# Operands of the block inverse in two buffers, one for each chunk of a tile, on 32 rows, and a tile of its own for the next k

**Profiler page.** The page is one execution under the profiler, slowest core; times in us unless marked ns, Lnnn a source line. Parts: engine busy times, 40 slices in busy tenths (PEclk is TensorE's granted clock), DMA queues, the critical chain, the costliest instruction groups (busy, mean ns, idle before and its releaser), DMA issues.

```text
span 936.3 us, 20917 instructions
## 1 busy us (share of the span) xinstructions
PE 841.8 (90%) x9148; PEld 714.3 (76%) x9148; DVE 426.7 (46%) x641; ACT 265.6 (28%) x464; POOL 281.0 (30%) x392
## 2 busy tenths in 40 slices
PE   1215599988999899989999999999999999999998
PEld 1215478867888788878888888887888989898988
DVE  5935465573656366646545534434413232323231
ACT  2111253223223322332233234542222222221221
POOL 3146898821960187018600000820000000000000
PEclk9857799999999999999999999999999999999999
DMA  6975583246323642263223153012010202010000
GB/s 163 223 154 120 137 184 99 85 111 153 98 65 75 160 101 67 71 160 81 65 64 92 36 133 96 1 51 68 1 68 1 68 1 68 1 67 1 34 1 35
DMA packets 130828, 76.28 MB, mean 81 GB/s; under 512 B 96816, under 2 KB 112688, under 8 KB 130736
## 3 DMA queue, kind: packets, MB, share of 16 engines
q1 hardware_dynamic: 128480, 73.89, 31.7%
q10 hardware_dynamic: 2256, 1.05, 0.4%
HBM read 53.18 MB, written 20.45 MB: 79 GB/s over the span
## 4 chain that ended last, share of the span: by engine, by line
PE 78%; SPq 8%; DMA 6%; DVE 4%; issue 2%; ACT 1%; ACTq 0%; DVEq 0%
PE psum L73 23%; PE psum L75 22%; PE psum L74 22%; PE psum L690 3%; DMA dram_f<-sol_f 2%; PE psum L624 2%; SPq L343 2%; PE psum L697 2%; SPq L389 2%; PE psum L651 1%; PE psum L676 1%; PE psum L662 1%; SPq L338 1%; PE psum L636 1%; SPq L379 1%
## 5 line engine op out<-in xcount | busy, mean ns | idle before, releaser
L990 DVE TENSOR_TENSOR sq<-relu 128x512 f32<-128x512 f32 x96 | 77.6, 809 | 156.4 <-ACT relu L1126 156.2
L75 PE MATMUL psum<-x_lo,wb 128*128 128x512 f32 x324 | 126.1, 389 | 0.0
L74 PE MATMUL psum<-x_hi,wb 128*128 128x512 f32 x324 | 126.1, 389 | 0.0
L73 PE MATMUL psum<-x_hi,wb 128*128 128x512 f32 x324 | 126.0, 389 | 0.0
L73 PE MATMUL psum<-x_hi,win 128*128 128x512 f32 x288 | 117.4, 408 | 9.5 <-DVE x_lo L979 8.4
L1126 ACT ACTIVATE relu<-psum 128x512 f32<-128x512 f32 x96 | 57.3, 597 | 217.5 <-PE psum L75 217.5
L106 POOL TENSOR_TENSOR sol_tmp<-sol_b,sol_f 128x31 f32<-128x31 f32 (+15 forms) x155 | 90.9, 587 | 89.2 <-DMA sol_b<-dram_b 77.4
L73 PE MATMUL psum<-sq_hi,wout 128*128 128x512 f32 x288 | 114.3, 397 | 1.0 <-DVE sq_lo L995 1.0
L75 PE MATMUL psum<-x_lo,win 128*128 128x512 f32 x288 | 114.1, 396 | 0.0
L74 PE MATMUL psum<-x_hi,win 128*128 128x512 f32 x288 | 114.0, 396 | 0.0
L75 PE MATMUL psum<-sq_lo,wout 128*128 128x512 f32 x288 | 112.5, 391 | 0.0
(11 more groups left out here) (99 smaller groups left out, 1215.8 us busy)
## 6 DMA issues: line engine op xcount, KB each, us to landing
kz<-in_kT SPq DMA_DIRECT2D x40, 192.0 KB, 3.6
v_t<-in_vn SPq DMA_DIRECT2D x12, 384.0 KB, 4.1
qa<-in_qT SPq DMA_DIRECT2D x24, 192.0 KB, 3.9
nz<-in_kn SPq DMA_DIRECT2D x24, 192.0 KB
x2T<-x SPq DMA_DIRECT2D x6, 768.0 KB, 4.2
x_raw<-x2T SPq DMA_DIRECT2D x6, 768.0 KB, 4.5
out_dram<-o_t SPq DMA_DIRECT2D x24, 192.0 KB, 1.9
raw_wb<-in_w SPq DMA_DIRECT2D x18, 192.0 KB, 4.6
```

The lines of the kernel that those rows point to most:

```text
L73: nc.tensor.matmul(out, lhs_hi, rhs_hi, start=first, stop=False)
L74: nc.tensor.matmul(out, lhs_lo, rhs_hi, start=False, stop=False)
L75: return nc.tensor.matmul(out, lhs_hi, rhs_lo, start=False, stop=last)
L990: nc.vector.tensor_tensor(d.sq[:], d.relu[:], d.relu[:], ALU.mult).then_inc(s.sq_ready, 1)
```

**Starting point.**

- median of 3 runs: 937.59 us (935.25 to 943.99)
- the profiled execution: 938.16 us, span 936.3 us
- PE busy: 841.8 us (90%)
- PE busy, 0 to 108 us: 32.45 us
- PE busy, 108 to 560 us (first layer, attention between): 436.90 us
- PE busy, 560 to 936 us (second layer): 372.42 us
- granted TensorE clock, 0 to 108 / 108 to 220 / 220 to 330 / from 330: 0.76 / 0.96 / 0.98 / 1.00
- idle PE before X (L651), time and releaser: 44.9 us: 29.6 DVE cg_first, 7.8 issue, 7.4 DMA f
- idle PE before the Gram products (L609): 27.2 us: DMA kz_first 16.3, DMA kz 10.9

**Reference program.**

```python
for t in range(S):
    kt, vt, bt = (k_n[:, :, t], v[:, :, t], beta[:, :, t, None])
    y[:, :, t] = einsum('bhd,bhde->bhe', q[:, :, t], state)
    v_old = einsum('bhde,bhd->bhe', state, kt)
    state = state + bt * einsum('bhd,bhe->bhde', kt, vt - v_old)
x = y as (tokens, 384)                      # 3072 tokens
h = maximum(x @ w_in, 0); x = (h * h) @ w_out          # 384 -> 2048 -> 384
h = maximum(maximum(x @ w1, x @ w2), x @ w3); out = h @ w_out2   # 384 -> 768 -> 384
```

**Modification.**

`fz`, `f1` and `ob` get two buffers, one for each chunk of a tile. `fz` and `f1` no longer hold zero halves: the X and G products read 32 rows of both operands instead of 128. The G products of the even chunk and the X products of the odd chunk are issued in turn in one block. The loads of both chunks' merge operands are issued together (`load_inverse`) at the end of a cycle. k for the Gram products has its own tile `kg`; `kz` holds k of the scan alone.

```diff
@@ -124,10 +124,10 @@
     acts = {"relu": ([P, TT], F32, 1), "sq": ([P, TT], F32, 1), "sq_hi": ([P, TT], F32R, NH), "sq_lo": ([P, TT], F32R, NH)}
     lent = {"x2": ([P, KD, TT], F32, 1)}
     scan = {
-        "kz": ([P, PAIRS, CH], F32, 1), "qa": ([P, 2, PAIRS, CH], F32, 1), "nz": ([P, 2, PAIRS, HD], F32, 1),
+        "kz": ([P, PAIRS, CH], F32, 1), "kg": ([P, PAIRS, CH], F32, 1), "qa": ([P, 2, PAIRS, CH], F32, 1), "nz": ([P, 2, PAIRS, HD], F32, 1),
         "sw": ([P, 2 * WIDE + CH - HD], F32, 1), "v_t": ([P, WIDE], F32, 1), "d_t": ([P, WIDE], F32, 1),
-        "fz": ([P, 2, PAIRS, CH], F32, 1), "f1": ([P, 2, PAIRS, HALF], F32, 1), "xt": ([P, PAIRS, HALF], F32, 1),
-        "ob": ([P, PAIRS, HALF], F32, 1), "cg": ([P, PAIRS, CH], F32, 1), "y67": ([P, BATCH, STEPS, CH], F32, 1),
+        "fz": ([P, PAIRS, CH], F32, 2), "f1": ([P, PAIRS, HALF], F32, 2), "xt": ([P, PAIRS, HALF], F32, 1),
+        "ob": ([P, PAIRS, HALF], F32, 2), "cg": ([P, PAIRS, CH], F32, 1), "y67": ([P, BATCH, STEPS, CH], F32, 1),
         "sol_b": ([P, HALF, HALF], F32, 1), "sol_f": ([P, HALF, HALF], F32, 1), "sol_tmp": ([P, HALF * HALF // 4], F32, 1),
         "beta_all": ([P, CYCLES * UNITS], F32, 1), "ssq": ([P, CYCLES * UNITS], F32, 1),
         "norm_all": ([P, CYCLES * UNITS], F32, 1), "c_all": ([P, CYCLES * UNITS], F32, 1),
...
@@ -156,7 +156,7 @@
     raw2 = allocate(nc, renamed("np", shared) | renamed("np", last_in_win) | in_f32("raw", wo_t) | renamed("np", rest)
                     | renamed("np", acts) | renamed("np", lent) | in_f32("raw", wb_t))
     rows = raw["rows"]
-    kz_of = [d.kz, *first["kz_first"]]
+    kg_of = [d.kz, *first["kz_first"]]
     cg_of = [d.cg, *first["cg_first"]]
     rows_of = [*first["rows_first"], rows, rows, rows]
     zero, one = d.units_t[:, 0:1], d.units_t[:, 1:2]
...
@@ -303,14 +296,24 @@
 
         @block.sync
         def _(sp):
-            def load_k(c, scanned):
+            def load_k(c):
+                if c > 0:
+                    sp.wait_ge(s.qk_done, c)
                 for r in range(2):
                     sp.dma_start(by_head(d.kz[half(r, HD)]), features(kT, c, r)).then_inc(s.kz_in, 16)
 
             def load_k_first(c):
                 sp.wait_ge(s.kt_zero, c)
                 for r in range(2):
-                    sp.dma_start(by_head(kz_of[c][half(r, HD)]), features(kT, c, r)).then_inc(kt_in[c], 16)
+                    sp.dma_start(by_head(kg_of[c][half(r, HD)]), features(kT, c, r)).then_inc(kt_in[c], 16)
+
+            def load_kg(c):
+                if c == 4:
+                    sp.wait_ge(s.kg_zero, 1)
+                else:
+                    sp.wait_ge(s.kk_done, c)
+                for r in range(2):
+                    sp.dma_start(by_head(d.kg[half(r, HD)]), features(kT, c, r)).then_inc(s.kg_in, 16)
 
             def load_q(c):
                 if c > 0:
...
@@ -363,21 +366,27 @@
                     sp.wait_ge(s.o0_stored, O_TILE)
                 else:
                     sp.wait_ge(s.o_stored, O_TILE * (c // 2))
+                if c > 1:
+                    sp.wait_ge(s.x_done, c - 1)
                 for h in range(2):
-                    sp.dma_start(d.ob[half(h, HALF)], dram_o[c // 2][c % 2, h].rearrange("u j i -> j u i")).then_inc(s.ob_in, 16)
+                    sp.dma_start(d.ob[c % 2][half(h, HALF)], dram_o[c // 2][c % 2, h].rearrange("u j i -> j u i")).then_inc(ob_in[c % 2], 16)
 
             def load_f1(c):
                 sp.wait_ge(s.ns_stored, 16 * (c // 2 + 1))
+                if c > 1:
+                    sp.wait_ge(s.x_done, c - 1)
                 for h in range(2):
-                    sp.dma_start(d.f1[half(h, HALF), h], dram_n[c // 2][c % 2, 0, h].rearrange("u j i -> j u i")).then_inc(s.f1_in, 16)
+                    sp.dma_start(d.f1[c % 2][half(h, HALF)], dram_n[c // 2][c % 2, 0, h].rearrange("u j i -> j u i")).then_inc(f1_in[c % 2], 16)
 
             def load_fz(c, hs=range(2)):
                 sp.wait_ge(s.fs_stored, 16 * (c // 2 + 1))
+                if c > 1:
+                    sp.wait_ge(s.fd_done, c - 1)
                 for b in range(2):
                     for h in hs:
                         r = 64 * h + HALF * b
-                        sp.dma_start(d.fz[r:r + HALF, h, :, HALF * b:HALF * b + HALF],
-                                     dram_f[c // 2][c % 2, b, h].rearrange("u j i -> j u i")).then_inc(s.fz_in, 16)
+                        sp.dma_start(d.fz[c % 2][r:r + HALF, :, HALF * b:HALF * b + HALF],
+                                     dram_f[c // 2][c % 2, b, h].rearrange("u j i -> j u i")).then_inc(fz_in[c % 2], 16)
 
             def store_f(i):
                 sp.wait_ge(s.solved, i + 1)
...
@@ -431,36 +440,32 @@
             load_piece(0)
             load_piece(1)
             load_piece(2)
-            sp.wait_ge(s.qk_done, 1)
-            load_k(1, True)
+            load_k(1)
             load_v(1)
             sp.dma_start(rows_of[2][:], kn[2]).then_inc(s.rows_in2, 16)
-            sp.wait_ge(s.ob_zero, 3)
             load_ob(0)
+            load_ob(1)
             sp.wait_ge(s.kk_done, 4)
             load_piece(4)
-            sp.wait_ge(s.fz_zero, 1)
+            sp.wait_ge(s.fz_zero, 2)
             store_f(0)
             load_f1(0)
             load_fz(0, [1])
+            load_f1(1)
+            load_fz(1)
             for c in (2, 3):
                 sp.wait_ge(s.cg_ready, c + 1)
                 store_blocks(c, BLOCKS, s.b_stored)
                 store_beside(c, s.o_stored)
             load_blocks(1)
-            sp.wait_ge(s.x_done, 1)
-            load_ob(1)
-            load_f1(1)
-            sp.wait_ge(s.fd_done, 1)
-            load_fz(1)
             load_q(1)
             load_kn(1)
             load_swapped(1)
             sp.wait_ge(s.b_stored, B_TILE)
             sp.wait_ge(s.o_stored, O_TILE)
             load_piece(3)
-            sp.wait_ge(s.qk_done, 2)
-            load_k(4, False)
+            load_kg(4)
+            load_k(2)
             load_v(2)
             place_last_heads(0)
             load_q(2)
...
@@ -469,13 +474,17 @@
             for i in range(5, FIRST_WB):
                 load_piece(i)
 
+            def load_inverse(c):
+                load_ob(c)
+                load_f1(c)
+                load_fz(c)
+
             for i in range(CYCLES - 1):
                 a, g = i + 1, i + 2
                 ca, cb = 2 * a, 2 * a + 1
                 more = g <= LAST
                 if more:
-                    sp.wait_ge(s.kk_done, 2 * g + 1)
-                    load_k(2 * g + 1, False)
+                    load_kg(2 * g + 1)
                     sp.wait_ge(s.cg_ready, 2 * g + 1)
                     store_blocks(2 * g, BLOCKS, s.b_stored)
                     store_beside(2 * g, s.o_stored)
...
@@ -483,25 +492,17 @@
                     store_x2(i - 1)
                 else:
                     store_f(1)
-                    load_ob(2)
-                    load_f1(2)
-                    load_fz(2)
+                    load_inverse(2)
+                    load_inverse(3)
                 if more:
-                    sp.wait_ge(s.kk_done, 2 * g + 2)
-                    load_k(ca, True)
                     sp.wait_ge(s.cg_ready, 2 * g + 2)
                     store_blocks(2 * g + 1, BLOCKS, s.b_stored)
                     store_beside(2 * g + 1, s.o_stored)
-                sp.wait_ge(s.x_done, ca + 1)
-                load_ob(cb)
-                load_f1(cb)
-                if more:
                     load_blocks(g)
+                if g < LAST:
+                    load_kg(2 * g + 2)
                 load_v(cb)
-                sp.wait_ge(s.fd_done, ca + 1)
-                load_fz(cb)
-                sp.wait_ge(s.qk_done, ca + 1)
-                load_k(cb, True)
+                load_k(cb)
                 load_q(cb)
                 load_kn(cb)
                 if i + 3 <= LAST:
...
@@ -510,11 +511,7 @@
                     sp.dma_start(rows[:], kn[i + 3]).then_inc(s.rows_in, 16)
                 if a < LAST:
                     load_v(cb + 1)
-                    sp.wait_ge(s.qk_done, cb + 1)
-                    if g < LAST:
-                        load_k(2 * g + 2, False)
-                    else:
-                        load_k(cb + 1, True)
+                    load_k(cb + 1)
                 place_last_heads(a)
                 if a < LAST:
                     load_q(cb + 1)
...
@@ -522,9 +519,8 @@
                     if i + 3 <= LAST:
                         load_swapped(i + 3)
                     store_f(g)
-                    load_ob(cb + 1)
-                    load_f1(cb + 1)
-                    load_fz(cb + 1)
+                    load_inverse(cb + 1)
+                    load_inverse(cb + 2)
 
 
             sp.wait_ge(s.xq_in, Y67 * CYCLES)
...
@@ -559,12 +555,11 @@
                                         pattern=[[-1, CH]], channel_multiplier=1).then_inc(s.mask_ready, 1)
             pool.wait_ge(s.mask_ready, 3)
```

(76 more changed lines are left out.)

**Predicted.** TensorE was taken to bound the kernel, nearly always busy outside the first 108 us. The sum was 937.6 - 7.1 - 7.8 - 1 + 13.5 = about 935 us, range 926 to 944.

**After the run.** Run time went up by 0.76%.

The changed kernel takes 945.08 us (median of 20 runs, 940.19 to 949.0), the kernel before 939.25 us (20 runs, 928.28 to 944.07). The ratio is 1.0076, 95% interval [1.0057, 1.0094]. The forecast was 935 us, with a range of 926 to 944.

The account below looks back on a forecast made before the run.

Parts of the forecast that it names:

- The queue: Loop, SyncE's queue: a second set of merge loads puts the odd chunk's k load about 4 to 6.5 us later.
- +13.5: Loop, three cycles: waits for the late k load of about 4 + 6 + 6 us instead of 2.5, so 13.5 us more.
- case against itself: Loop: k loads 8 to 10 us late, clock sags, three waits cost 27 us, 948 us; slower by over 1% given 0.12.
- main case: Loop: k load about 4 to 6.5 us later in three cycles; in all about 935 us, within 1% given 0.66.
- The prologue: Before the first layer: y of chunk 0 starts at 73.8 instead of about 81, 7.1 us less, carried to the first layer.
- X of the odd chunk and the order in turn: Loop: four late loads for X no longer waited for, 7.8 us less; G and X in turn, perhaps 1 us less.

**Why the prediction was wrong.**

The main cause of the outcome is that the loads of the odd chunk's merge operands were put ahead of the next k load in SyncE's in-order queue: TensorE waited 15.2 us for k in three places, where it had waited 2.5 us, and then lost another 11.4 us because it ran at its lower clock behind these waits (the times are of one trace at the kernel's median). With only those loads moved behind the k load the kernel took 928.8 us instead of 945, 1.2% under the kernel before; with the late k load left out it took 924.9 us, with no wait for k and no fall of the clock behind these products.

Point by point, measured in a trace of the changed kernel that lies at its median (945.26 us). Tiles are numbered from 0; the three stretches meant here run from the even chunk's Gram products to the next k_s block, in the cycles that form the Gram products of tiles 3, 4 and 5.

- **The queue.** It was forecast that a second set of eight loads makes the k load 4 to 6.5 us late and that the waits are 4, 6 and 6 us. They were 3.46, 5.25 and 6.52 us; the second set held the queue for 4.15 us. This step was right in place and size.
- **The step that failed** is what followed from it, "+13.5". It priced the waits as idle time alone. The measured sum for these three stretches is +24.1 us (22.52 + 25.48 + 26.78 against 16.05 + 17.20 + 17.46): 12.7 us of wait and 11.4 us at the lower clock. When the wait was filled with matmuls, the stretch of tile 4 came down from 25.48 to 21.44 us with the clock at 1.00, although k came as late; that kernel as a whole was no faster (945.8 us): its trace lost as much in pauses elsewhere and where the filling was too short. The forecast kept the clock for its case against itself, 948 us, which tied it to k loads 8 to 10 us late; they were no later than its main case said, and the clock fell all the same. The trace of before held a price: its waits for k were at most 1.36 us, but behind its wait of 3.06 us for X's operands the clock was at the lower level and the products took 1.6 us longer (7.01 us against 5.44 behind shorter waits). At 1.6 us for each of the three waits the forecast would have been about 940 us, an estimate; the longer waits cost 3.0 to 4.2 us each. The Trainium skill's page "TensorE: Matmul & The Clock Gate", section "HAM oscillation — how this bites in real kernels", describes this chain, a wait for a DMA after which the next matmuls start cold. This case's traces agree: the granted clock is 0.50 for 8 us after a wait of 5.25 us.
- **The prologue** (all before the first feed-forward layer). 7.1 us less was forecast (its own rows give 7.2). The first layer started 4.9 us earlier (103.88 against 108.74 us), and in seven traces with that order it started between 103.3 and 109.1. The missing part begins at the first X products, which started 1.5 us later than before (64.78 against 63.29 us): the early load of ob for chunk 1 stood in the queue ahead of the store of the first inverse, which went out 4 us later, and the forecast had not looked at what stands ahead of the store. With that load behind the store the store went out at 48.4 to 50.1 us in three traces instead of 51.8 to 54.9. What this is worth is not shown: the first layer started at 102.3, 104.4 and 104.7 us, and with this move alone the kernel took 944.8 us.
- **X of the odd chunk and the order in turn.** 7.8 us of waits for its loads were to go, and went; a pause of 1.6 us inside the block, which no load ends, came instead. The five stretches from k_s to f_d fell from 47.8 to 35.0 us, 12.8 us instead of 8.8. The order was mis-sized at 1 us: 64 X products alone take as long as 64 four-tile Gram products, and that was read as a floor on the rate of issue. It is none. 128 products in turn take 1.1 us, and with the order undone each stretch took 0.8 us more and the kernel was 5.0 us slower. Another 1.6 us of the 12.8 is the lower clock that had followed the 3.06 us wait, and about 1 us stays unassigned.
- **The sum**: -4.9 + 24.1 - 12.8 = +6.4 us; the spans differ by 7.2 (943.5 and 936.3), and the ratio says 7.1 (0.0076 x 939). It was forecast as -7.1 - 8.8 + 13.5 = -2.4. The two smaller errors, 2.2 us too good and 4.0 us too bad, partly cancel, which is luck. Of the 10 us between 935 and 945, 1.7 come from the base: the kernel before took 939.25 us over 20 runs, and the forecast started from 937.6.
- **The rows.** The prediction gave the 32 rows instead of 128 no price. For the speed of the products that is right, 128 rows in turn are as fast. But with 128 rows the changed kernel takes 940.1 us, as the clock comes back sooner after the waits; where there were no waits 32 and 128 rows were the same (921.5 and 921.1 us). It is the 64 X products right behind the wait that decide: with them alone on 128 rows the clock cost 1.4 to 2.2 us after each wait (941.8 us in all), with only the others on 128 rows 3.0 and 3.9 us. Why they do is open.

Open is also the cause of pauses of 1 to 4 us inside blocks of small products. In 13 of 15 traces with double buffers one of them stands near the end of the same block, that of the G and X products in turn of tile 4.

**What to carry to other kernels.**

An early load is not free in an in-order queue: before moving one ahead, list what stands behind it and which of that is waited for, and put the load that an engine waits for first. Price a wait of TensorE that grows past some 3 us at 1.4 to 1.9 times its length (here 3.5 us became 6.5, 5.25 became 9.4, 6.2 became 8.9), and look in the trace of before for a wait of that length: what ran behind it shows the price. A double buffer wants its second load behind the critical one, not beside its twin: with the loads put in that order in the loop and in the prologue, this change turns from 0.8% slower to 1.9% faster.

**What the runs showed of the hardware.**

- After waits of TensorE for k of 1.1 to 1.8 us the granted clock stayed at 1.00; after the one of 2.45 us too. After waits for k of 2.8 to 6.5 us it fell to the 1.2 GHz level, and the work behind them took 2.6 to 4.2 us longer on 32 rows. The length alone does not decide: behind pauses of 1.56, 1.58, 1.80, 1.86, 1.87 and 2.37 us inside a block of small products the clock fell as well (at 1.58 us the stretch took 1.6 us more than at 1.57 us in another trace), and behind eight others of 1.3 to 1.9 us it did not.
- 32x32 products that alternate between four column groups start every 8.6 ns (128 in 1.1 us), those that alternate between two every 17 to 18 ns (64 in 1.1 to 1.2 us), with 32 or with 128 rows alike. The Trainium skill's page "TensorE: Matmul & The Clock Gate", section "Part 3: Packing small matmuls — row/col tiling", says that narrow outputs on separate groups of 32 PSUM partitions run concurrently. The traces agree: the stretch with four groups in turn takes 6.61 us on 32 rows and 6.64 us on 128, with two 7.43 us.
- Where the 64 X products right behind a long wait read 128 rows instead of 32, the lower clock cost 1.4 to 2.2 us instead of 2.7 to 4.2. Where the clock had not fallen, the rows made no difference.
- SyncE's queue of DMA issues passes about two issues in 0.96 us when it flows, but four small ob issues took 9.69 us behind the weights' loads at 37.9 us.
